# Attention and two expert layers: the last output banks stored one by one, and the first down weights split earlier

### Which function is being tuned?

```python
def _moe_ref(x, w_in, w_out):
    h = x @ w_in
    g = np.where(h > 0.0, h, 1.0 * (np.exp(np.minimum(h, 0.0)) - 1.0))
    return (g @ w_out).astype(np.float32)

def _moe2_ref(x, w_in, w_out, s, b):
    h = x @ w_in
    r = np.maximum(h, 0.0)
    g = s * (r * r) + b
    return (g @ w_out).astype(np.float32)
```

### Which lines change?

At the end, each of the six banks of `ps_y` gets a semaphore increment of its own (`y_ready`) behind its last matmul. VectorE copies banks 0, 2 and 4, ScalarE banks 1, 3 and 5, each as soon as its bank is final, and SyncE waits for the banks in that order. Before, banks 0 to 2 went to ScalarE and 3 to 5 to VectorE, behind `g_used` of the whole down product. Earlier evacuations stay as they were. In the first slot `hi_w_out(0)` moves from behind `elu_exp(0, 0)` to ahead of `copy_tile(0, 1)` on ScalarE, and `lo_w_out(0)` on VectorE from behind `lo_g(0, 1)` to ahead of `elu_max(0, 1)`.

```diff
             def store(blk):
                 n = blk - NB
                 for m in range(NO):
-                    if m < 3:
+                    if blk == 2 * NB - 1:
+                        sp.wait_ge((dve_evac, act_evac)[m % 2], evac_count(blk) + m // 2 + 1)
+                    elif m < 3:
                         sp.wait_ge(act_evac, evac_count(blk) + m + 1)
                     else:
                         sp.wait_ge(dve_evac, evac_count(blk) + m - 2)
@@ down
                             mm = pe.matmul(ps_y[:, m, :], g[a][:, sl % 2, f, m * P:(m + 1) * P], wo[x][:, sl % 2, f, :],
                                            start=(first and q == 0), stop=(last and q == 2))
-                if u == units - 1:
+                        if sl == SLOTS - 1 and f == 0:
+                            mm.then_inc(y_ready, 1)
+                if u == units - 1 and not (sl == SLOTS - 1 and f == 0):
                     mm.then_inc(g_used, 1)
@@ ScalarE
             copy_tile(0, 0)
             hi_w_plain(1)
+            hi_w_out(0)
             copy_tile(0, 1)
             hi_x(0, 6)
             copy_tile(0, 2)
             elu_exp(0, 1)
             copy_tile(0, 3)
             hi_g(0, 1)
             elu_exp(0, 0)
-            hi_w_out(0)
             copy_tile(1, 0)
...
             hi_g(SLOTS - 1, 0)
-            evacuate(2 * NB - 1)
+            for m in range(1, NO, 2):
+                act.wait_ge(y_ready, m + 1)
+                act.activation(ostage[m], ps_y[:, m, :], ACT.Copy).then_inc(act_evac, 1)
@@ VectorE
             lo_x(0, 6)
+            lo_w_out(0)
             elu_max(0, 1)
             sum_x(0, 3)
             lo_g(0, 1)
-            lo_w_out(0)
             elu_max(0, 0)
...
             lo_g(SLOTS - 1, 0)
-            evacuate(2 * NB - 1)
+            for m in range(0, NO, 2):
+                dve.wait_ge(y_ready, m + 1)
+                dve.tensor_copy(ostage[m], ps_y[:, m, :]).then_inc(dve_evac, 1)
```

More of the change, by code:

```diff
@@ L191, in attention_moe_moe2 @@
         g_used = sem("g_used")
+        y_ready = sem("y_ready")
         act_evac = sem("act_evac")
```

### What does the profiler show before the change?

The page is one execution under the profiler, slowest core; times in us unless marked ns, Lnnn a source line. Parts: engine busy times, 40 slices in busy tenths (PEclk is TensorE's granted clock), DMA queues, the critical chain, the costliest instruction groups (busy, mean ns, idle before and its releaser), DMA issues.

```text
span 885.1 us, 14880 instructions
## 1 busy us (share of the span) xinstructions
PE 853.1 (96%) x5660; PEld 777.0 (88%) x5660; DVE 621.1 (70%) x976; ACT 448.7 (51%) x928; POOL 66.7 (8%) x84
## 2 busy tenths in 40 slices
PE   5999789999999999999999999999999999999997
PEld 4888789999989999999999889989889898898995
DVE  6999887787776666755658886887756558555553
ACT  7999976545655344453435543535433235332322
POOL 5556510000000000000000000000000000000000
PEclk9999999999999999999999999999999999999999
DMA  8789925645525434353352654636645344553411
GB/s 193 189 185 201 207 63 193 213 155 190 213 91 218 168 128 170 131 185 136 129 194 74 211 178 163 207 131 228 211 143 190 131 138 171 190 189 133 138 52 72
DMA packets 44192, 143.94 MB, mean 163 GB/s; under 512 B 5120, under 2 KB 15200, under 8 KB 44128
## 3 DMA queue, kind: packets, MB, share of 16 engines
q1 hardware_dynamic: 44128, 143.07, 49.7%
HBM read 108.97 MB, written 34.08 MB: 162 GB/s over the span
## 4 chain that ended last, share of the span: by engine, by line
PE 84%; DVE 5%; ACT 3%; issue 3%; POOL 2%; DMA 2%; SPq 1%; DVEq 0%; POOLq 0%; ACTq 0%
PE ps_h L600 36%; PE ps_y L636 22%; PE ps_y L629 21%; DMA qbd<-in_qt 2%; PE ps_h L549 1%; PE ps_s L472 1%; ACT prob L669 1%; POOL v L438 1%; POOL q_half L431 1%; DVE hsum L1103 1%; PE ps_xd L525 1%; PE ps_t L496 1%; DVE prob L923 1%; DVE xs_lo L974 1%; PE ps_sd L481 1%
## 5 line engine op out<-in xcount | busy, mean ns | idle before, releaser
L1103 DVE TENSOR_TENSOR hsum<-hsum,ps_h 128x384 f32<-128x384 f32 x322 | 176.9, 551 | 167.0 <-PE ps_h L600 164.3
L600 PE MATMUL ps_h<-xs_hi,wc_hi 128*128 128x384 f32 x644 | 218.8, 340 | 1.8 <-DVE hsum L1103 1.6
L600 PE MATMUL ps_h<-xs_lo,wc_hi 128*128 128x384 f32 x644 | 217.4, 338 | 0.0
L600 PE MATMUL ps_h<-xs_hi,wc_lo 128*128 128x384 f32 x644 | 217.3, 337 | 0.0
L820 ACT ACTIVATE act_out<-act_out,sb 128x768 f32<-128x768 f32 x48 | 49.5, 1031 | 228.6 <-DVE act_out L1118 228.6
L600 PEld LDWEIGHTS ps_h<-xs_hi,wc_hi 128*128 128x128 f32 x644 | 121.0, 188 | 12.2 <-issue 1.5
L600 PEld LDWEIGHTS ps_h<-xs_lo,wc_hi 128*128 128x128 f32 x644 | 121.0, 188 | 8.8
L1124 DVE TENSOR_TENSOR g_lo<-act_out,g_hi 128x768 fp32r<-128x768 f32 x96 | 91.5, 954 | 49.6 <-ACT g_hi L831 49.6
L600 PEld LDWEIGHTS ps_h<-xs_hi,wc_lo 128*128 128x128 f32 x644 | 121.0, 188 | 0.0
L636 PE MATMUL ps_y<-wo_hi,g_hi 128*128 128x512 f32 x288 | 113.0, 392 | 1.5 <-ACT xsum L841 1.5
L636 PE MATMUL ps_y<-wo_hi,g_lo 128*128 128x512 f32 x288 | 113.9, 395 | 0.0
(11 more groups left out here) (89 smaller groups left out, 1089.7 us busy)
## 6 DMA issues: line engine op xcount, KB each, us to landing
wc_hi<-wc_kept SPq DMA_DIRECT2D x30, 896.0 KB, 4.5
wc_lo<-wc_kept SPq DMA_DIRECT2D x30, 896.0 KB, 6.4
wstage<-in_w_out SPq DMA_DIRECT2D x48, 512.0 KB, 3.6
wc_kept<-wc_hi SPq DMA_DIRECT2D x16, 896.0 KB, 3.6
wc_kept<-wc_lo SPq DMA_DIRECT2D x16, 896.0 KB, 6.3
wstage<-in_w_in SPq DMA_DIRECT2D x18, 512.0 KB, 7.1
kall<-in_kt SPq DMA_DIRECT2D x16, 288.0 KB, 4.5
qbd<-in_qt SPq DMA_DIRECT2D x32, 144.0 KB, 4.4
```

The source lines that it names most:

```text
L600: mm = pe.matmul(o, wc[a][:, sl % 2, W_SLOT[k], c * P:(c + 1) * P], xs[x][:, X_SLOT[k], c, :], start=(c == 0 and q == 0), stop=(c == 1 and ...
L1103: dve.tensor_tensor(part(sl, *out_at), part(sl, *in_at), ps_h[:, prod_number(sl, pos) % 2, 0:TH], op).then_inc(h_added, 1)
```

### How long did it take before?

| what | value |
|---|---|
| median of 3 runs | 888.83 us (888.66 to 889.57) |
| the profiled execution | 886.9 us |
| its span | 885.1 us, clock granted to TensorE 0.997 |
| TensorE busy with matmuls | 853.1 us, 96% of the span |
| VectorE busy | 621.1 us, 70% |
| ScalarE busy | 448.7 us, 51% |
| first and last start of the 18 matmuls that make the six last banks final | 874.27 and 878.12 us |

### What was predicted before the run?

The prediction took TensorE to bound the kernel, with 853.1 of 885.1 us in matmuls. It summed 888.83 - 1.8 (wait before the down product) - 3.0 (end) = 884.0 us, range 883.0 to 885.6.

### Faster or slower?

The kernel now needs 0.75% less time.

| | kernel before | changed kernel |
|---|---|---|
| median | 889.25 us (888.66 to 890.83, 5 runs) | 883.07 us (881.30 to 884.89, 5 runs) |
| ratio to before | | 0.9925, 95% interval 0.9908 to 0.9941 |
| the profiled execution and its span | 886.9, 885.1 us | 881.78, 880.0 us |
| TensorE busy with matmuls | 853.1 us, 96% | 856.6 us, 97% |
| mean granted clock of the profiled execution | 0.997 | 0.994 |

The ratio means 5.2 to 8.2 us less, with 6.7 in the middle, where 4.8 was forecast and 5.8 was the most that the forecast's range allowed (888.83 - 883.0). The median of 883.07 us itself lies just inside the range of 883.0 to 885.6. Applied to the 888.83 us that the forecast started from, the ratio gives 882.2 us, which lies outside. The two profiled executions lie only 5.1 us apart, which is the first sign that one trace of before did not tell all.

The account below looks back on a forecast made before the run.

Parts of the forecast that it names:

- What bounds the kernel, and where the change acts: Whole kernel: TensorE matmuls fill 853.1 of 885.1 us; only its standstill or time after its last matmul can be won.
- The moved weights fit into idle time: Ahead of first down product: high part (1.04 us) fits ScalarE's idle 1.12, low part (1.23) VectorE's 1.49; nothing delayed.
- Minus 1.8 us for the wait: Start of the down product: TensorE's 1.79 us wait for the first down weights' low part goes, with no new wait.
- The end: 3.0 us, between 2.6 and 3.3: After the last matmul: banks 0 to 4 stored while TensorE works; minus 2.6 to 3.3 us, taken as 3.0.
- the tail behind the last issue: From last store issue to span end: 3.35 us, staying (minus 2.6 in all) or shrinking to 2.6 (minus 3.3).
- The feared other side: Bank copies slow matmuls and moved weights delay ScalarE's copy by 1.04 us: near 889.5 us; within 0.2% 0.04, slower 0.01.

### Why the gain was larger than forecast: a lost clock behind the wait, and an end that was transfer bound

The changed kernel took 6.3 us less than before on average of all executions (in the first timing the ratio was 0.9925, 0.9908 to 0.9941). It wins at two places: TensorE no longer waits for the first down weights, which is worth 3.0 us on average, and the last stores start while TensorE still works, which is worth 3.3. The main cause of what the forecast of 4.8 us lacked is TensorE's clock. The kernel before let TensorE stand for 1.79 us ahead of the first down product, and in five of eight traces that kept this wait the granted clock then fell from full to half (2.4 to 1.2 GHz) for some 3.4 us, which cost 1.5 us more. Without the wait it did not fall there in any of eight traces.

Two distances carry the account below. One runs from the start of the second tile of the first slot to the first copy of a finished block, and the other from the end of the last matmul to the end of the span.

- **What bounds the kernel, and where the change acts** was right: TensorE's matmuls filled 96% of the span, and the gain came from the first down product and from the end. Between the first block's end and the last matmul nothing of the change shows, though this distance is not quite fixed: steps of about 0.45 us, 1.3 us together, come and go in traces of both kernels. It was 625.50 us on average in six traces of before and 625.20 in three of the changed kernel. That 0.3 us is taken as chance; it was not tested.
- **The moved weights fit into idle time** was right. ScalarE's and VectorE's idle stretches of 1.12 and 1.49 us took them, and 0.18 and 0.35 us were left.
- **Minus 1.8 us for the wait** was the step that failed. The forecast took the idle time of one row, 1.79 us, as the whole price and put the clock at nothing. In itself the wait was worth 2.1 us: 136.29 us for the first distance with it, 134.19 without. The idle row does not count that groups of matmuls in a row overlap (without the wait the first down group starts at 127.53, 0.17 us before the group ahead of it ends), nor that the first matmuls behind the wait start slowly (0.46 us instead of 0.35 from the first group to the next). On top came the clock, 137.76 against 136.29 us, in five of eight traces, so 0.9 us on average. Together that is 3.0 us and not 1.8. The step read the price of a wait from one execution, and that was one in which the clock had stayed up. The share of five in eight is itself a small sample, so the 0.9 is an estimate.
- **That the clock fell because of the idle stretch** rests on four things. Between the attention and the last matmul no trace had a fall anywhere but behind that stretch, as it was or lengthened. With the stretch lengthened to 3.57 us the kernel took 2.3 to 4.4 us more than before, where the wait alone is 1.8 us longer, and the one trace had the fall. With seven useless matmuls in the stretch the one trace had full clock, where a trace of the kernel before with the same low clock up to there (0.66 from 110 to 115 us in both) fell to 0.57 at 131 to 135 us. And without the stretch no trace had a fall there. What the timings add is weak: with the filling the kernel took 888.5 us against 889.15 in the same series, which agrees with a loss of 0.9 us but is not clear of none. Why the clock stayed up in three of the eight is not shown. The Trainium skill, in the page "TensorE: Matmul & The Clock Gate", section "What's actually happening", says that the gate judges TensorE's activity in windows that run freely and do not start with the kernel. That five of eight executions fell and three did not agrees with this; no run here shows the windows themselves.
- **The end: 3.0 us, between 2.6 and 3.3** was right in its mechanism and a little small. The end of the span stood 6.57 us behind the last matmul on average of six traces, and now 3.31 of three, so 3.3 us were won. The term that was mis-sized is the tail behind the last issue, which the forecast let shrink by 0 to 0.75 us and took at about 0.4; it shrank by 0.9 (3.5 to 2.6). The old end was set by six transfers of 256 KB that ran back to back for 4.1 us, while their issues took 3.1 us. With the stores held back until the last bank was copied the end stayed at 6.57 us, so early copies alone are worth nothing, and with halved stores it fell to 5.26. The last store is issued 0.7 us behind the last matmul and not 3.1, so 2.4 us earlier (2.6 were forecast), and the time for which it had stood behind the other five went too.
- **The feared other side**, matmuls slowed by copies beside them, did not come: the 18 last matmuls took 3.85 us from the first start to the last (872.46 to 876.31), as before (874.27 to 878.12).

The new sum is 2.1 + 0.9 + 3.3 = 6.3 us, and 6.3 us with a standard error of 0.34 were measured. That they meet so closely is in part luck, as the 0.9 and the measured value are each uncertain by some tenths.

What limits the new end is the last bank's own chain, 3.3 us: 0.6 us of copy, 2.1 us from issue to landing, and some 0.5 us from there to the end of the span. A store of 128 KB in place of 256 landed after 1.8 us instead of 2.0. The Trainium skill, in the page "DMA: Bandwidth & Descriptors", section "Latency and other measured facts", gives about 2 us as the fixed cost of a DMA; the two landing times agree with that.

### What carries over to other kernels?

Price a wait of the engine that bounds the kernel by several traces and not by one. Look at the granted clock in the microseconds behind the wait, because here a stretch of 1.8 us cost 2.1 us in some executions and 3.6 in others. At the end of a kernel, ask which of copies, issues and transfers runs without a gap from first to last, and start that one earlier. Here only the stores mattered, and copying early without storing early gave nothing.

### What did the runs show of the hardware?

- An idle stretch of 1.79 us between long busy stretches was enough for TensorE's granted clock to fall to half for some 3.4 us, in five of eight traces, and one of 3.57 us in the one trace taken. In 17 of 19 traces the clock also fell between 102 and 117 us, in the last attention steps with their waits of 0.9 to 1.3 us.
- Half the clock for 3.4 us cost 1.5 us (137.76 against 136.29) and not the 1.7 that half speed would take from matmuls alone. Where the rest went was not traced.
- Six stores of 128 KB in rows of 1 KB ran at 260 to 279 GB/s, six of 256 KB in rows of 2 KB at some 380.
- Steps of about 0.45 us appeared in some traces and not in others: one in the third block behind the first, which took 127.02 or 126.55 us, and two that came together, in the two blocks behind it (126.90 or 126.45, and 118.12 or 117.70 to the last matmul). No row explains them; they were left open.
